# A shorter nested VectorE loop with constant waits, and a raw copy of rows and logits out of PSUM

### What does this kernel compute?

```python
X = np.fft.fft(np.fft.fft(x, axis=1), axis=2).real            # (8, 3072, 256)

def moe(x, logits, w1, w2):                                     # 8 experts, w1 (8, 256, 1024), w2 (8, 1024, 256)
    expert_idx = np.argmax(logits, axis=1)
    probs = softmax(logits)                                     # sum + 1e-9
    gate_w = probs[np.arange(N), expert_idx]
    for e in range(E):
        mask = expert_idx == e
        out[mask] = gate_w[mask, None] * (np.maximum(x[mask] @ w1[e], 0.0) @ w2[e])

x = moe(X.reshape(24576, 256), X @ w_gate, w1, w2)
xn, en = x / (norm(x) + 1e-6), expert_emb / (norm(expert_emb) + 1e-6)
out = moe(x, xn @ en.T / tau, w1_2, w2_2)
```

### What does the change do?

The chain's semaphore is cleared at the end of each block, so that its waits are on constants; the weight chain likewise at the end of each weight. The loop body of VectorE becomes 6 blocks, in a loop of 2 inside a loop of 8, and group 0 is no longer unrolled ahead of the loop. ScalarE copies 2 x 264 elements out of PSUM in one instruction as soon as the down projection is done; squares, maximum and subtraction of the logits read this copy, and the scale is applied where the high and the low half are made. TensorE's next down projection waits for the copy instead of the scaled rows.

```diff
-    def end(self):
+    def end(self, again=False):
         assert self.n == self.per, (self.n, self.per)
+        if again:
+            self.eng.sem_clear(self.sem)
...
-                    pe.wait_ge(sm["rows_out"], 2 * b)
+                    pe.wait_ge(sm["rows_out"], b if first_layer else 2 * b)
...
+            def rows_raw(b, par):
+                act.wait_ge(sm["y_done"], b + 1)
+                if later(b, 2):
+                    act.wait_ge(sm["rows_lo"], b - 1)
+                s.activation(raw[:, par], y_ps[:, :, 0:W2C], ACT.Identity).then_inc(sm["rows_out"], 1)
...
             def rows_high(b, par, m):
-                act.wait_ge(sm["rows_out"], 2 * b + 2)
+                act.wait_ge(sm["scale"], b + 1)
...
-                s.activation(parts[:, par, :, 0:D], scaled[:], ACT.Identity).then_inc(sm["rows_hi"], 1)
+                for r in range(2):
+                    last = s.activation(parts[:, par, r, 0:D], raw[:, par, r, 0:D], ACT.Identity, scale=sc[:, 3, r:r + 1])
+                last.then_inc(sm["rows_hi"], 1)
...
-                    s.activation(sq[:, r], y_ps[:, r, 0:D], ACT.Square, accum_out=sc[:, 5, r:r + 1]).then_inc(sm["sumsq"], 1)
+                    s.activation(sq[:, r], raw[:, par, r, 0:D], ACT.Square, accum_out=sc[:, 5, r:r + 1]).then_inc(sm["sumsq"], 1)
...
-                    squares(b - 2)
+                    rows_raw(b - 2, par)
+                    squares(b - 2, par)
                 for i in range(4):
                     if up:
                         h_part(b, par, i)
-                    if i == 0 and ep:
+                    if i == 0 and ep and not first_layer:
                         rows_part(b - 2, par, m - 1)
...
-                v.tensor_tensor(parts[:, par, :, D:2 * D], scaled[:], parts[:, par, :, 0:D],
-                                ALU.subtract).then_inc(sm["rows_lo"], 1)
+                for r in range(2):
+                    last = v.scalar_tensor_tensor(parts[:, par, r, D:2 * D], raw[:, par, r, 0:D], sc[:, 3, r:r + 1],
+                                                  parts[:, par, r, 0:D], ALU.mult, ALU.subtract)
+                last.then_inc(sm["rows_lo"], 1)
...
-                ch = Chain(dve, sm["ep"], EP, b)
+                ch = Chain(dve, sm["ep"], EP, 0)
                 e = dve.value_load(at(blocks[0:1, 0, :], b), min_val=0, max_val=E - 1)
-                dve.wait_ge(sm["y_done"], b + 1)
-                dve.wait_ge(sm["sumsq"], 2 * b + 2)
+                dve.wait_ge(sm["rows_out"], b + 1)
...
-                ch.step(v.tensor_reduce(sc[:, 11, :], y_ps[:, :, D:W2C], AX.X, ALU.max))
+                ch.step(v.tensor_reduce(sc[:, 11, :], raw[:, par, :, D:W2C], AX.X, ALU.max))
...
+                dve.wait_ge(sm["sumsq"], 2 * b + 2)
                 scale_of_norm(ch, nc, sc[:, 3, :], sc[:, 5, :], XEXP, sc[:, 1, :])
...
-                pos = Chain(dve, sm["pos"], 3, b)
-                pos.step(v.tensor_tensor(rt[:, 4, 0, :], base[:, 1, :], r_ps[:, 0:E], ALU.add))
+                ch.step(v.tensor_tensor(rt[:, 4, 0, :], base[:, 1, :], r_ps[:, 0:E], ALU.add))
...
-                ch.end()
+                ch.end(again=True)
...
-            def weight(e, i):
-                q, i = i // STEPS, i % STEPS
+            def weight(e, q, i):
...
-                    scale_of_sumsq(ch, nc, wmax[:, 3:4], (W1EXP, W2EXP)[q], wmax[:, 4:5])
+                    scale_of_sumsq(ch, nc, wmax[:, 3:4], W1EXP, wmax[:, 4:5])
+                    ch.step(v.tensor_scalar(wmax[:, 3:4], wmax[:, 3:4], wexp[:, bass.ds(q, 1)], None, ALU.mult))
...
-                def group(e):
-                    for i in range(GROUP):
-                        step(GROUP * e + (4 + i), i % 2, (GROUP // 2) * e + (2 + i // 2),
-                             total=(e, i // STEPS) if i % STEPS == 2 else None)
-                        weight(e, i)
-
-                group(0)
-                with dve.Fori(1, E) as e:
-                    group(e)
+                with dve.Fori(0, E) as e:
+                    with dve.Fori(0, 2) as q:
+                        for i in range(STEPS):
+                            step(GROUP * e + STEPS * q + (4 + i), i % 2, STEPS * e + (STEPS // 2) * q + (2 + i // 2),
+                                 total=2 * e + q if i == 2 else None)
+                            weight(e, q, i)
```

More of the change, by code:

```diff
@@ L1283, in moe_phase @@
         wmax = sb("wmax", [P, 6])
+        wexp = sb("wexp", [P, 2])
         wscale = k["wscale"]
@@ L1294, in moe_phase @@
     if first_layer:
-        scaled = sb("scaled", [P, 2, D])
+        raw = sb("raw", [P, 2, 2, W2C])
     tailA = sb("tailA", [P, 2, 2, 2])
@@ L1315, in moe_phase @@
             "sp_passed", "x_hi", "x_lo", "rows_hi", "rows_lo", "rows_end", "sumsq", "root", "fac", "exp", "cnt", "tri",
-            "pos", "ready", "w_in0", "w_in1", "w_sumsq", "w_all", "w_scale", "w_hi", "w_lo", "w_out", "dvW", "winv",
+            "exps_in", "ready", "w_in0", "w_in1", "w_sumsq", "w_all", "w_scale", "w_hi", "w_lo", "w_out", "dvW", "winv",
             "table", "table_ps", "pad_out", "pad_out_sp")
     sm = {n: sem(f"m{layer}_" + n) for n in names}
-    EP = 22 if first_layer else 1
+    EP = 25 if first_layer else 1
     def at(tensor_slice, idx):
@@ L1542, in rows_part, with squares @@
                 act.wait_ge(sm["scale"], b + 1)
[L1543 to L1546, removed]
+                if later(b, 2):
                     act.wait_ge(sm[f"sc{par}"], 32 * m)
                 for r in range(2):
-                    dst = scaled[:, r] if first_layer else xout[:, par, r, :]
-                    s.activation(dst, y_ps[:, r, 0:D], ACT.Identity, scale=sc[:, 3, r:r + 1]).then_inc(sm["rows_out"], 1)
+                    s.activation(xout[:, par, r, :], y_ps[:, r, 0:D], ACT.Identity, scale=sc[:, 3, r:r + 1]).then_inc(sm["rows_out"], 1)
+            def rows_raw(b, par):
+                act.wait_ge(sm["y_done"], b + 1)
+                if later(b, 2):
+                    act.wait_ge(sm["rows_lo"], b - 1)
+                s.activation(raw[:, par], y_ps[:, :, 0:W2C], ACT.Identity).then_inc(sm["rows_out"], 1)
             def rows_high(b, par, m):
-                act.wait_ge(sm["rows_out"], 2 * b + 2)
+                act.wait_ge(sm["scale"], b + 1)
                 if later(b, 2):
                     act.wait_ge(sm[f"sc{par}"], 32 * m)
-                s.activation(parts[:, par, :, 0:D], scaled[:], ACT.Identity).then_inc(sm["rows_hi"], 1)
-            def squares(b):
-                act.wait_ge(sm["y_done"], b + 1)
+                for r in range(2):
+                    last = s.activation(parts[:, par, r, 0:D], raw[:, par, r, 0:D], ACT.Identity, scale=sc[:, 3, r:r + 1])
+                last.then_inc(sm["rows_hi"], 1)
+            def squares(b, par):
+                act.wait_ge(sm["rows_out"], b + 1)
                 if later(b, 1):
@@ L1697, in epilogue_a @@
             def epilogue_a(b, par, total=None):
-                ch = Chain(dve, sm["ep"], EP, b)
+                ch = Chain(dve, sm["ep"], EP, 0)
                 e = dve.value_load(at(blocks[0:1, 0, :], b), min_val=0, max_val=E - 1)
-                dve.wait_ge(sm["y_done"], b + 1)
-                dve.wait_ge(sm["sumsq"], 2 * b + 2)
+                dve.wait_ge(sm["rows_out"], b + 1)
                 if total is not None:
[L1705 to L1708, removed]
+                    dve.wait_ge(sm["w_all"], total + 1)
+                    tot = Chain(dve, sm["dvW"], SSTEPS + 1, 0)
                     tot.step(v.tensor_scalar(wmax[:, 4:5], w_tot, SSTINY, None, ALU.max))
                 rscale, rid = tailB[:, :, 0], tailB[:, :, 1]
-                ch.step(v.tensor_reduce(sc[:, 11, :], y_ps[:, :, D:W2C], AX.X, ALU.max))
-                ch.step(v.tensor_tensor(rt[:, 0], y_ps[:, :, D:W2C], sc[:, 11, :].unsqueeze(2).to_broadcast([P, 2, E]), ALU.subtract))
+                ch.step(v.tensor_reduce(sc[:, 11, :], raw[:, par, :, D:W2C], AX.X, ALU.max))
+                ch.step(v.tensor_tensor(rt[:, 0], raw[:, par, :, D:W2C], sc[:, 11, :].unsqueeze(2).to_broadcast([P, 2, E]), ALU.subtract))
+                dve.wait_ge(sm["sumsq"], 2 * b + 2)
                 scale_of_norm(ch, nc, sc[:, 3, :], sc[:, 5, :], XEXP, sc[:, 1, :])
@@ L1742, in epilogue_c @@
             def epilogue_c(b, par, m):
-                ch = Chain(dve, sm["ep"], EP, b)
+                ch = Chain(dve, sm["ep"], EP, 0)
                 ch.n = 16
-                pos = Chain(dve, sm["pos"], 3, b)
                 rid = tailB[:, :, 1]
                 dve.wait_ge(sm["tri"], b + 1)
-                pos.step(v.tensor_tensor(rt[:, 4, 0, :], base[:, 1, :], r_ps[:, 0:E], ALU.add))
-                pos.step(v.tensor_tensor(base[:, 1, :], base[:, 1, :], r_ps[:, E:2 * E], ALU.add))
-                pos.step(v.tensor_tensor(rt[:, 4, 1, :], rt[:, 4, 0, :], rt[:, 3, 0, :], ALU.add))
-                pos.end()
+                ch.step(v.tensor_tensor(rt[:, 4, 0, :], base[:, 1, :], r_ps[:, 0:E], ALU.add))
```

(22 more changed lines are left out.)

### Where does the old version spend its time?

One profiled execution on the slowest core, in us unless ns is written; L12 is line 12 of the kernel. 1 busy time (PEld: TensorE's weight loads), 2 busy tenths in 40 slices (PEclk: granted clock), 3 DMA queues, 4 the chain that ended last, 5 costly groups with the idle time before them and its releaser, 6 DMA issues. The chain is left out here.

```text
span 2719.4 us, 77561 instructions
## 1 busy us (share of the span) xinstructions
PE 2493.3 (92%) x21132; PEld 2139.0 (79%) x21133; DVE 1572.5 (58%) x5399; ACT 1138.1 (42%) x2732; POOL 841.9 (31%) x825
## 2 busy tenths in 40 slices
PE   6999529999999999999999959999999999999997
PEld 3666418888788878787878848888888888888886
DVE  5776767878788877788878843333333333333332
ACT  1555655555554555455555522323232222323232
POOL 0577643333333333333333311211111121212111
PEclk9999759999999999999999979999999999999999
DMA  8675753443333333333433742121212121221210
GB/s 265 214 241 167 257 151 74 104 103 102 98 102 99 98 91 101 100 99 93 104 100 83 237 140 52 48 52 47 52 46 52 46 54 44 51 50 48 49 47 23
DMA packets 332979, 270.86 MB, mean 100 GB/s; under 512 B 264705, under 2 KB 287245, under 8 KB 327313
## 3 DMA queue, kind: packets, MB, share of 16 engines
q1 hardware_dynamic: 298480, 163.89, 24.1%
q0 software_dynamic: 30944, 87.54, 10.1%
q10 hardware_dynamic: 3392, 17.84, 1.8%
HBM read 117.14 MB, written 101.87 MB: 81 GB/s over the span
## 5 line engine op out<-in xcount | busy, mean ns | idle before, releaser
L1463 PE MATMUL m_y_ps<-wall,m_h 128*128 x9888 | 1140.3, 276 | 49.7 <-DVE m_h L1674 24.2
L1439 PE MATMUL m_h_ps<-m_xT,wall 128*128 128x256 f16 x9888 | 1116.3, 273 | 37.6 <-DMA m_xT<-m_xparts 22.4
L1463 PEld LDWEIGHTS m_y_ps<-wall,m_h 128*128 128x128 f16 x9888 | 958.4, 98 | 195.3 <-issue 63.7
L1439 PEld LDWEIGHTS m_h_ps<-m_xT,wall 128*128 x9888 | 968.9, 98 | 152.9 <-issue 38.4
L1538 ACT ACTIVATE m_h<-m_h_ps 128x512 f16<-128x512 f32 x824 | 479.7, 599 | 883.2 <-PE m_h_ps L1439 881.5
L1674 DVE SCALAR_TENSOR_TENSOR m_h<-m_h_ps,m_h 128x512 f16<-128x512 f32 x824 | 550.2, 688 | 380.2 <-ACT m_h L1538 368.5
L1865 POOL DMA_INDIRECT out<-m_xout,m_dest x206 | 200.3, 972 | 908.1 <-ACT m_xout L1550 874.8
L1865 POOL DMA_INDIRECT rows<-m_xout,m_dest x206 | 229.8, 1115 | 490.7 <-DVE m_xout L1680 457.4
L535 POOL DMA_INDIRECT rows<-rowbuf,dest x192 | 206.5, 1076 | 91.1 <-issue 44.8
L1849 POOL TENSOR_TENSOR m_xparts<-m_xin,m_xparts 128x512 f16<-128x512 f32 x103 | 115.7, 1123 | 313.0 <-ACT m_xparts L1531 313.0
L1567 ACT ACTIVATE m_sq<-m_y_ps 128x256 f32<-128x256 f32 x206 | 77.1, 379 | 266.9 <-PE m_y_ps L1463 266.9
(11 more groups left out here) (226 smaller groups left out, 1746.2 us busy)
## 6 DMA issues: line engine op xcount, KB each, us to landing
m_xin<-rows SPq DMA_DIRECT2D x103, 258.0 KB
m_wf<-in_moe_w SPq DMA_DIRECT2D x32, 512.0 KB, 5.7
w_parts<-m_wparts SPq DMA_DIRECT2D x16, 1024.0 KB, 8.9
wall<-w_parts ACTq DMA_DIRECT2D x16, 1024.0 KB, 4.9
wall<-in_moe_w SPq DMA_DIRECT2D x28, 512.0 KB, 6.8
wall<-in_x_direct SPq DMA_DIRECT2D x7, 1536.0 KB, 11.5
wall<-in_x_mirror POOLq DMA_DIRECT2D x7, 1536.0 KB, 13.2
w2t<-in_w_turned SPq DMA_DIRECT2D x16, 512.0 KB, 4.0
```

The lines of the kernel that those rows point to most:

```text
L1439: last = t.matmul(h_ps[:, f // 2, f % 2, :], w[:, wp, c, f * P:(f + 1) * P], xT[:, par, xp, c, :], start=(n == 0), stop=(n == 3 * KC - 1))
L1463: last = t.matmul(y_ps[:, r, 0:cols], h[:, par, hp, f, r * P:(r + 1) * P], w[:, wp, f, 0:cols], start=(n == 0), stop=(n == 3 * FC - 1))
```

### How long did it take before?

| what | value |
|---|---|
| time, median of 3 runs | 2713.8 us (2711.67 to 2718.27) |
| profiled execution, time and span | 2721.19 us and 2719.4 us |
| PE busy, share of the span | 2493.3 us, 92% |
| DVE busy | 1572.5 us, 58% |
| ACT busy | 1138.1 us, 42% |
| low half of the rows, DVE L1680, mean of one | 684 ns |
| square of the rows, ACT L1567, mean of one | 379 ns |
| scaled rows, ACT L1550 (first layer), mean of one | 470 ns |

### What happened to the run time?

Slower: a run takes 0.77% more time than it did.

The changed kernel takes 2739.5 us in the median of seven runs, against 2715.65 us before: the ratio is 1.0077, with a 95% interval from 1.0063 to 1.0091. The forecast was 2682 us. Nearly the whole difference lies in the first expert layer: from the first to the sixteenth matmul of the weight sum (L1456 before, L1461 after, once in six blocks) the traces show 1044.5 us before and 1063.4 us after, 18.9 of the 20.4 us between the two profiled spans. TensorE is idle for 58.4 us of this stretch before and for 72.2 us after.

A forecast was written before the change was run, and what follows sets the result against it. It took VectorE's nearly full chain to bound the first expert layer, with TensorE waiting. Loop edges 25 less, added work 10 back, fewer collisions 15 less: 30 us less, 2682 us, range 2640 to 2718.

The forecast's parts named there:

- VectorE's cycle sets the pace there: First expert layer: VectorE's chain opens TensorE's gaps, roughly 100 us over sixteen groups; VectorE is nearly full, so delays stay.
- fewer collisions with GpSimd: First expert layer: GpSimd's subtraction starts about 0.6 us earlier, saving perhaps 0.3 us in half of 96 blocks, 15 us.
- added work: First expert layer: squares wait for the copy, low half becomes two instructions, one more weight step; 10 us back.
- the saved loop edge: VectorE's loop in the first expert layer: seven edges times 2.7 to 4.4 us, 19 to 31 us less.
- The strongest rival: VectorE's shorter loop fetches its body at each of sixteen edges; with added work about 2745 us; chance of slower 0.14.
- Constant waits: VectorE's chain: constant waits by themselves should give little, since the register work hides under the running instruction.

### Why was the prediction wrong?

It forecast 30 us less; the kernel took 0.77% more, about 21 us. The main cause of the slower time is that the raw copy splits VectorE's low half of the rows into two instructions: with the two put together again the changed kernel was some 14 us faster. Three things in the prediction were right: the change acts in the first expert layer, VectorE's cycle sets the pace there, and the shorter loop ended the fetching of its code at the jumps back. Its miss of 51 us divides by the two halves of the change. For the loop it forecast 25 us less, and the loop alone took about 5 us more. For the raw copy it forecast 5 us less (15 for fewer collisions with GpSimd, less 10 for added work), and the raw copy alone took about 14 us more. Three steps failed.

**Main cause of the loss: work added to VectorE was sized too small, at "about 0.1 us a block, 10 us back".** The raw copy makes the low half of the rows two VectorE instructions of 256 columns in place of one of 512, and it holds VectorE for 0.78 instead of 0.59 us a block; the wait for the squares inside the chain adds 0.09 us more (read from the trace, not tested alone). With the two put together into one instruction, which then uses the scale of the first row set for both, the changed kernel fell from 2739.5 to 2725.05 us. With the raw copy alone, in the old loop, the kernel was 0.51% slower. The prediction had VectorE as nearly full, gave the split no figure of its own, and its 0.1 us a block does not follow from its parts: the squares' wait alone was put at 0.6 us, half of it hidden.

**The largest miss: the saved loop edge was worth 19 us, the low end of what was forecast, but it was counted alone.** Six jumps back were saved, not seven, at 3.2 us each. Left out was what the same edit takes away: the first expert had been unrolled, and its two groups of six blocks took 66.2 and 66.5 us; in the loop they took 69.1 and 70.1. And the 13 other groups became 1.3 us longer than those that had no edge before. With the loop alone the kernel was 0.20% slower, not faster. In the trace of the loop alone the 1.3 us stand in a longer weight step, in later starts of the weight's low halves and in more frequent collisions with GpSimd. Only the weight step was taken out, by half a microsecond, and the timed runs did not show it; so the cause of the 1.3 us is read and not shown.

**The collision with GpSimd did not become rarer.** The prediction gave 15 us for GpSimd's subtraction starting about 0.6 us earlier, because ScalarE would reach the next input sooner. It did not start earlier: in the median it stands 6.63 us behind the first matmul of the up projection, before and after. VectorE's four small instructions beside it took 1.42 us on the mean instead of 1.35. By the traces the two halves work against each other: of the 78 blocks behind the first expert, 23 were without a collision before, 31 with the raw copy alone, 13 with the loop alone and 18 with both. So the raw copy did make collisions rarer, though not by an earlier subtraction, and the four fell by 0.09 us a block on the mean (1.30 against 1.39) instead of about 0.15; the loop took back more. That the collision matters is shown by a kernel in which ScalarE makes the high half of the rows before that of the next input: GpSimd's subtraction starts 0.8 us later, and the time falls by some 19 us. The Trainium skill, "SBUF — State Buffer", section "SBUF: two separate sides", says that GpSimd and a VectorE instruction with two SBUF inputs take turns on one port pair for a whole instruction. The trace agrees: the small tensor_tensor took 0.95 us beside GpSimd's 1.12 us and 0.15 us elsewhere, and two relu pieces, which read PSUM and one SBUF tile, kept their 1.29 us beside it. A small tensor_scalar, with one SBUF tile and a scalar out of SBUF, was held too: 1.12 us in place of 0.23.

**The strongest rival gave nearly the right time for a wrong reason.** It said about 2745 us, if the shorter loop fetched its code at each edge. In the changed kernel it does not: 61 packets of code against 132, longest idle 1.7 against 4.3 us. But with the first expert unrolled ahead of the same loop, without the raw copy, it did, with 131 packets, and the kernel took 2753.07 us. The Trainium skill, "Runtime: NRT & Kernel Launch", section "Instruction fetch mechanics", says that a taken branch whose target is not in the current two pages of instructions forces a fetch. The traces agree as far as they go: the body of about 960 instructions is fetched again, and one of 345 is or is not, by what lies ahead of it. No run here moved the body by itself.

The two halves account for the sum: 0.51% and 0.20% alone, 0.77% together, within their intervals.

### What carries over to other kernels?

Where an engine paces a stage, write down every instruction that a change adds to or takes from that engine for one block, waits and splits too, before counting what else it frees; here 0.13 us in each of 103 blocks, 13 us, came back as 14 us. A loop made shorter must be compared with all the code that it replaces, unrolled first passes among them, and the packets of the code queue tell whether its body is fetched again. A time that fits a theory doesn't show the theory: look for the row that only it would leave.

### What did the runs show that was not expected?

- Constant waits saved nothing in the chain: from the first norm step to the counts VectorE took 2.28 us a block with values computed in registers and 2.29 us with constants and a cleared semaphore (medians, loop alone), although the instructions recorded for six blocks fell from 480 to 345.
- VectorE has two ways of running this layer. In the unrolled first expert it started each block about 1.0 us after the down projection, met no collision (0.81 us for the four small instructions in all twelve blocks), and its groups took 66 us. In the loop it mostly starts 2 us after, collides, and stays late. The missing collision is not the whole reason: with the first expert unrolled ahead of the short loop, 8 of its 12 blocks collided, and its groups still took 66.8 and 67.0 us. Six unrolled blocks are about 300 recorded VectorE instructions, against 345 and 480 in the two loops; whether that is the reason was not tested.
- The same six-block body cost nothing in code fetching when the loop held all experts, and about 2.8 us a pass when the first expert stood unrolled ahead of it.
